# A routed mixture of experts behind a dense layer: gate logits of two chunks on VectorE, and a last f tile that ends tile by tile

### Which function is being tuned?

```python
# attention over 2 x 8 heads of 768 x 64, only between rows whose hash buckets agree; then, in float32:
x = np.ascontiguousarray(attn_out.transpose(0, 2, 1, 3)).reshape(B * S, H * D)      # 1536 x 512

def _moe_ref(x, w_in, w_out):                      # w_in 512 x 2048, w_out 2048 x 512
    h = x @ w_in
    g = h * (1.0 / (1.0 + np.exp(-h)))
    return (g @ w_out).astype(np.float32)

def _moe2_ref(x, w_skip, w_gate, w1, w2):          # w_gate 512 x 8, w1 8 x 512 x 1024, w2 8 x 1024 x 512
    skip_score = x @ w_skip
    do_compute = skip_score > 0
    out = x.copy()
    xc = x[do_compute]
    logits = xc @ w_gate
    e_idx = np.argmax(logits, axis=1)
    logits_s = logits - logits.max(-1, keepdims=True)
    probs = np.exp(logits_s)
    probs /= probs.sum(-1, keepdims=True) + 1e-09
    gate_w = probs[np.arange(len(xc)), e_idx]
    y = np.zeros_like(xc)
    for e in range(E):
        mask = e_idx == e
        h = np.maximum(xc[mask] @ w1[e], 0.0)
        y[mask] = gate_w[mask, None] * (h @ w2[e])
    out[do_compute] = xc + y
    return out.astype(np.float32)
```

### What was edited?

For chunks 0 and 1 TensorE makes no gate steps. The gate columns come by a broadcast DMA to all 128 partitions, with the rows in the eight experts' interleaved order, into half of `w2_raw`, and the skip row into `xs`. ScalarE copies one column at a time into one of two PSUM banks (`spread_gate_row`), and VectorE multiplies each of the four token tiles by it and sums along the row (`gate_dot`, `tensor_tensor_reduce`): nine columns, one in each of the first nine f tiles of the next chunk. The early load of the second half of `w2_raw` waits for the spreads that read it. In the last chunk, the closing f tile is ended token tile by token tile (`finish_tile`), each with its own signal, and copies, turns and logits of the tiles are woven between. VectorE's first three pieces of `w2_lo` now wait for the scattered rows. The diff is shown without blank lines, without the declarations of semaphores and the shorter argument list of `turn`.

```diff
@@ -40,6 +40,7 @@
 NT = N // P
 GROUPS = (slice(0, NT - TT), slice(NT - TT, NT))
+DOT_TILES = 10
 E, F2 = 8, 1024
@@ -259,6 +260,11 @@
         rank_ps = logit_ps[:, 64:64 + (NT + 1) * E].rearrange("p (t e) -> p t e", e=E)
         xst_ps, ht_ps, moe_ps = bank[0:2], [bank[2:4], bank[4:6]], bank[6:8]
+        gate_all = w2_raw[:, 1].rearrange("p n d -> p (n d)")
+        gate_rows = [gate_all.rearrange("p (d e) -> p d e", e=E)[:, :, e] for e in range(E)] + [xs[:, 0, 0:DM]]
+        products = [xs[:, 1 + i, 0:DM] for i in range(3)]
+        row_ps = (turn_ps, logit_ps)
         const_in, proj_in, wgs_in = sem("const_in"), sem("proj_in"), sem("wgs_in")
@@ -314,6 +322,7 @@
         w1_t = moe2_w1.rearrange("e (c p) f -> p (e c) f", p=P)
         w2_t = moe2_w2.rearrange("e (n p) d -> p (e n) d", p=P)
         out_t = out.rearrange("(b p j) d -> p b j d", p=P, j=KT)
+        gate_row = moe2_w_gate.rearrange("(o d) e -> o (d e)", o=1)
         def work_banks(p, idx):
@@ -486,8 +495,15 @@
             store_inverse(PAIRS - 1)
             spread_inverse(PAIRS - 1)
+            def load_gate_rows(i):
+                cols = bass.ds(i * DM, DM)
+                sp.dma_start(gate_all[:, cols], gate_row[:, cols].to_broadcast([P, DM])).then_inc(gate_in, 16)
             def early_loads(c, i):
+                if c == 0:
+                    load_gate_rows(i)
                 if c == NCH - 2:
                     sp.dma_start(w1_raw[:].rearrange("p s c f -> p (s c) f")[:, bass.ds(i, 1), :],
                                  w1_t[:, bass.ds(i, 1), :]).then_inc(early_in, 16)
@@ -497,13 +513,21 @@
             for c in range(NCH):
-                with sp.Fori(int(c == 0), FT // 2 - 1) as i:
-                    n = FT * c + 2 * i
-                    load_wi(n + 1, 2 * i + 1, 1)
-                    load_wo(n, 2 * i, 0)
-                    load_wi(n + 2, 2 * i + 2, 0)
-                    load_wo(n + 1, 2 * i + 1, 1)
-                    early_loads(c, i)
+                def load_tiles(begin, end):
+                    with sp.Fori(begin, end) as i:
+                        n = FT * c + 2 * i
+                        load_wi(n + 1, 2 * i + 1, 1)
+                        load_wo(n, 2 * i, 0)
+                        load_wi(n + 2, 2 * i + 2, 0)
+                        load_wo(n + 1, 2 * i + 1, 1)
+                        early_loads(c, i)
+                if c < NCH - 1:
+                    load_tiles(int(c == 0), FT // 2 - 1)
+                else:
+                    load_tiles(0, FT2 // 2)
+                    sp.wait_ge(gate_row_ready, 2 * E + 1)
+                    load_tiles(FT2 // 2, FT // 2 - 1)
                 n = FT * (c + 1) - 2
                 load_wi(n + 1, FT - 1, 1)
                 load_wo(n, FT - 2, 0)
@@ -512,6 +536,8 @@
                 load_wo(n + 1, FT - 1, 1)
                 early_loads(c, FT // 2 - 1)
                 if c == 0:
+                    load_gate_rows(0)
+                    sp.dma_start(xs[:, 0, 0:DM], moe2_w_skip.rearrange("(o d) -> o d", o=1).to_broadcast([P, DM])).then_inc(gate_in, 16)
                     continue
                 store_rows(c - 1)
@@ -728,19 +754,6 @@
                     last = pe.matmul(logit_ps[:, t * (E + 1):(t + 1) * (E + 1)], yt[:, buffer, d * P:(d + 1) * P],
                                      wgs[:, d, :], start=(d == 0), stop=(d == DT - 1))
                 return last
-            def gate_step(c, t):
-                n = TT * c + t
-                if t == 0:
-                    pe.wait_ge(logit_read, c + 1)
-                else:
-                    pe.wait_ge(turn_free, n)
-                    last = logit(t - 1, (n - 1) % 2)
-                if t < TT:
-                    turn(n, t, turn_ps)
-                else:
-                    last.then_inc(logit_full, 1)
             def ranks_of(g):
@@ -772,18 +785,7 @@
                 else:
                     pe.wait_ge(y_act, 2 * c)
                     pe.wait_ge(y_dve, 2 * c)
-                    if c == 1:
-                        pe.wait_ge(wgs_in, 32)
-                    gate_step(c - 1, 0)
                     project(n, True, False, 0)
-                    gate_step(c - 1, 1)
-                    hidden(n + 2, c, 0)
-                    gate_step(c - 1, 2)
-                    project(n + 1, False, False, 1)
-                    gate_step(c - 1, 3)
-                    hidden(n + 3, c, 1)
-                    gate_step(c - 1, 4)
-                    project(n + 2, False, False, 0)
                 def tiles(n):
                     hidden(n, c, 0)
@@ -792,25 +794,46 @@
                     project(n, False, False, 0)
                 last = c == NCH - 1
-                with pe.Fori(2 if c else 1, FT // 2 - last) as i:
+                with pe.Fori(1, FT // 2 - last) as i:
                     tiles(FT * c + 2 * i)
                 if last:
                     ranks_of(0)
                     tiles(FT * NCH - 2)
-                project(FT * c + FT - 1, False, True, 1)
-            for t in range(TT):
+                if not last:
+                    project(FT * c + FT - 1, False, True, 1)
+            def finish_tile(t):
+                rows = slice(t * P, (t + 1) * P)
+                pe.matmul(acc_ps[t][:], g_hi[:, 1, rows], wo_hi[:, 1, :], start=False, stop=False)
+                pe.matmul(acc_ps[t][:], g_hi[:, 1, rows], wo_lo[:, 1, :], start=False, stop=False)
+                pe.matmul(acc_ps[t][:], g_lo[:, 1, rows], wo_hi[:, 1, :], start=False, stop=True).then_inc(last_done, 1)
+            def last_turn(t):
                 pe.wait_ge(y_act if t % 2 == 0 else y_dve, 2 * (NCH - 1) + t // 2 + 1)
-                turn(NT - TT + t, t, last_turn_ps[t])
-            pe.wait_ge(logit_read, NCH)
-            for t in range(TT):
+                turn(NT - TT + t, last_turn_ps[t])
+            def last_logit(t):
                 if t % 2 == 0:
-                    pe.wait_ge(turn_free, NT - TT + t // 2 + 1)
+                    pe.wait_ge(turn_free, t // 2 + 1)
                 else:
                     pe.wait_ge(last_turned, t // 2 + 1)
-                last = logit(t, t)
-            last.then_inc(logit_full, 1)
+                return logit(t, t)
+            pe.wait_ge(wo_ready, FT * NCH + 2)
+            pe.wait_ge(g_ready, FT * NCH)
+            pe.wait_ge(wgs_in, 32)
+            finish_tile(0)
+            finish_tile(1)
+            last_turn(0)
+            finish_tile(2)
+            last_turn(1)
+            last_logit(0)
+            finish_tile(3)
+            last_turn(2)
+            last_logit(1)
+            last_turn(3)
+            last_logit(2)
+            last_logit(3).then_inc(logit_full, 1)
             ranks_of(1)
@@ -982,9 +1005,17 @@
             for h in (0, 1):
                 split_x(PAIRS // 2 - 1, PAIRS - 1, 1, h)
-            def turned_back(n, buffer, bank):
-                act.wait_ge(turn_full, n + 1)
-                act.copy(yt[:, buffer, :], bank[:]).then_inc(turn_free, 1)
+            def turned_back(t):
+                act.wait_ge(turn_full, t + 1)
+                act.copy(yt[:, t, :], last_turn_ps[t][:]).then_inc(turn_free, 1)
+            def spread_gate_row(k):
+                if k == 0:
+                    act.wait_ge(gate_in, 16 * (E + 1))
+                if k >= 2:
+                    act.wait_ge(dots_done, TT * (k - 1))
+                act.copy(row_ps[k % 2][:], gate_rows[k % (E + 1)]).then_inc(gate_row_ready, 1)
             def exponentials_of(g):
                 act.wait_ge(below_ready, g + 1)
@@ -993,14 +1024,13 @@
             for c in range(NCH):
                 last = c == NCH - 1
                 if c:
-                    n0 = TT * (c - 1)
-                    for j in range(4):
+                    for j in range(DOT_TILES):
                         f_tile(FT * c + j, FT // 2 * c + j // 2, j % 2, True)
-                        for t in {1: (0, 1), 2: (2, 3)}.get(j, ()):
-                            turned_back(n0 + t, t % 2, turn_ps)
+                        if j < E:
+                            spread_gate_row((E + 1) * (c - 1) + j + 1)
                     if last:
                         exponentials_of(0)
-                with act.Fori(2 if c else 1, FT // 2 - last) as i:
+                with act.Fori(DOT_TILES // 2 if c else 1, FT // 2 - last) as i:
                     for s in (0, 1):
                         f_tile(FT * c + 2 * i + s, FT // 2 * c + i, s, True)
                 if last:
@@ -1008,11 +1038,15 @@
                         f_tile(FT * NCH - 2 + s, FT // 2 * NCH - 1, s, False)
                     act.activation(table[:], cst[:, 0:1], ACT.Exp)
+                    break
                 act.wait_ge(out_done, FT * (c + 1) + 2)
                 for t in range(0, TT, 2):
                     act.copy(y[:, TT * c + t, 0:DM], acc_ps[t][:]).then_inc(y_act, 1)
+                spread_gate_row((E + 1) * c)
             for t in range(0, TT, 2):
-                turned_back(NT - TT + t, t, last_turn_ps[t])
```

(55 more changed lines are left out.)

### What did one profiled run look like?

The page is one execution under the profiler, slowest core; times in us unless marked ns, Lnnn a source line. Parts: engine busy times, 40 slices in busy tenths (PEclk is TensorE's granted clock), DMA queues, the critical chain, the costliest instruction groups (busy, mean ns, idle before and its releaser), DMA issues.

```text
span 683.3 us, 10961 instructions
## 1 busy us (share of the span) xinstructions
PE 639.3 (94%) x3420; PEld 567.0 (83%) x3420; DVE 343.8 (50%) x580; ACT 360.2 (53%) x564; POOL 376.2 (55%) x259
## 2 busy tenths in 40 slices
PE   4799999999999999899999999999999946999996
PEld 4689999999999998688878888878888746999995
DVE  6677768676776865433334233332332460464452
ACT  2266777777777787433335344344555330543450
POOL 3357889898989852655554355544555551222231
PEclk9599999999999999999999999999999966999999
DMA  6857778595878821433333343643444648799710
GB/s 146 175 114 167 166 175 188 136 234 123 206 168 180 191 71 34 125 98 95 104 120 113 121 155 123 193 136 118 148 139 144 217 159 293 273 372 321 249 60 23
DMA packets 96699, 108.86 MB, mean 159 GB/s; under 512 B 36739, under 2 KB 63587, under 8 KB 96672
## 3 DMA queue, kind: packets, MB, share of 16 engines
q1 hardware_dynamic: 95072, 105.42, 56.0%
q0 software_dynamic: 1600, 3.10, 1.2%
HBM read 73.88 MB, written 13.45 MB: 128 GB/s over the span
## 4 chain that ended last, share of the span: by engine, by line
PE 82%; DMA 6%; DVE 4%; issue 2%; ACT 2%; POOL 1%; SPq 1%; POOLq 0%; ACTq 0%; DVEq 0%
PE bank L706 18%; PE value_ps L643 12%; PE bank L830 9%; PE bank L842 6%; PE bank L715 6%; PE bank L717 6%; PE bank L716 6%; PE work_ps L604 5%; PE score_ps L622 4%; PE score_ps L625 4%; DMA q_lm<-shift_rows 2%; PE bank L728 2%; DVE half_max L1113 1%; PE work_ps L592 1%; DMA k_mask<-hi_rows 1%
## 5 line engine op out<-in xcount | busy, mean ns | idle before, releaser
L1386 POOL TENSOR_TENSOR probs_lo<-probs,probs_hi 128x772 fp32r<-128x772 f32 x84 | 159.7, 1904 | 47.7 <-ACT probs L914 47.5
L1419 POOL TENSOR_TENSOR wo_lo<-raw_rows,wo_hi 128x512 fp32r<-128x512 f32 x48 | 62.6, 1305 | 127.5 <-ACT wo_hi L969 127.5
L912 ACT ACTIVATE probs_hi<-score_ps 128x768 fp32r<-128x768 f32 x96 | 78.5, 817 | 62.7 <-PE score_ps L625 61.7
L1113 DVE TENSOR_REDUCE half_max<-work_ps 128x1 f32<-128x384 f32 x184 | 98.5, 553 | 24.4 <-PE work_ps L604 18.4
L1187 DVE TENSOR_TENSOR gf<-bank,sig 128x512 f32<-128x512 f32 x48 | 33.2, 692 | 138.6 <-ACT sig L973 138.6
L973 ACT ACTIVATE sig<-bank 128x512 f32<-128x512 f32 x48 | 28.7, 598 | 115.1 <-PE bank L706 115.1
L1415 POOL TENSOR_TENSOR wi_lo<-raw_rows,wi_hi 128x512 fp32r<-128x512 f32 x48 | 76.7, 1597 | 16.1 <-ACT wi_hi L935 12.3
L715 PE MATMUL bank<-wo_hi,g_hi 128*128 128x512 f32 x192 | 75.8, 395 | 2.7 <-DVE g_lo L1189 2.0
L914 ACT ACTIVATE probs<-score_ps 128x768 f32<-128x768 f32 x96 | 77.8, 810 | 0.0
L717 PE MATMUL bank<-wo_hi,g_lo 128*128 128x512 f32 x192 | 74.8, 390 | 0.0
L716 PE MATMUL bank<-wo_lo,g_hi 128*128 128x512 f32 x192 | 74.8, 389 | 0.0
(11 more groups left out here) (155 smaller groups left out, 1238.9 us busy)
## 6 DMA issues: line engine op xcount, KB each, us to landing
w_raw<-in_moe_w SPq DMA_DIRECT2D x8, 2048.0 KB, 9.5
raw_rows<-in_moe_w_in SPq DMA_DIRECT2D x48, 256.0 KB, 2.8
raw_rows<-in_moe_w_out SPq DMA_DIRECT2D x48, 256.0 KB, 2.6
w_raw<-in_moe_w SPq DMA_DIRECT2D x16, 512.0 KB, 3.9
w_more<-in_moe_w SPq DMA_DIRECT2D x4, 2048.0 KB, 9.1
q_hh<-hi_rows SPq DMA_DIRECT2D x32, 192.0 KB, 3.4
expert_rows<-pad_rows SPq DMA_DIRECT2D x19, 257.0 KB, 4.5
raw_q<-in_q SPq DMA_DIRECT2D x16, 192.0 KB, 4.3
```

Source lines behind the costliest of these rows:

```text
L912: act.activation(probs_hi[s % RING][:, :, 0:HALF], score_ps[s % 2][:, :, 0:HALF], ACT.Exp, scale=float(D) ** -0.5)
L1113: dve.tensor_reduce(half_max[a][:, x, h:h + 1], ps, AX.X, ALU.max).then_inc(work_free, 1)
L1386: pool.tensor_tensor(probs_lo[s % RING][:], probs[s % 2][:], probs_hi[s % RING][:].bitcast(F32), ALU.subtract).then_inc(probs_ready, 1)
```

### How long did it take before?

| what | value |
|---|---|
| median of three runs (lowest, highest) | 686.41 us (685.33, 687.14) |
| the profiled execution: its time, its span | 685.12 us, 683.3 us |
| mean granted TensorE clock of the span, as a share of full speed | 0.968 |
| TensorE busy | 639.3 us, 94% of the span |
| VectorE, ScalarE, GpSimd busy | 343.8, 360.2, 376.2 us |
| TensorE in the chain that ended last | 82% of the span |
| stretch 370.5 to 446.5 us (chunk 1): TensorE, VectorE, ScalarE, GpSimd busy | 76.0, 22.4, 30.5, 37.7 of 76 us |
| the same stretch: share of the DMA engines | 0.46 |
| stretch 550 to 570 us (between dense and expert stage): TensorE busy | 5.06 of 20 us |

### What did the forecast say?

The prediction took TensorE to set the pace in the dense stage, with VectorE still fitting. Terms of 9.3 + 1.7 + 1.7 = 12.7 us gave 673.7 us, near 674, range 671 to 680.

### Did it help?

The kernel now needs 1.8% less time.

The kernel after took 673.55 us (672.51 to 673.61, four runs) beside 685.87 us before: a ratio of 0.982, 95% interval 0.9805 to 0.9836, so 12.3 us faster (11.2 to 13.4). Its profiled execution took 673.61 us, with a span of 671.7 us. In a second comparison the ratio was 0.9818 (0.9804 to 0.9833).

What follows compares the result with a forecast made beforehand.

Steps and rivals of the forecast that it cites:

- gate work taken off TensorE: Dense stage, chunks 1 and 2: removing four tiles' gate products and three turns saves 4.6 us per chunk, 9.3 us in all.
- the woven end: End of the last chunk: first tile's copy begins about 2.1 us earlier, some turns and logits fall between closing matmuls; 1.7 us.
- the price of a product: Dense stage, VectorE: a 512-column product costs 0.69 us like gf, a tile with four 4.5 us against TensorE's 5.5 us.
- The strongest way to the other side: Dense stage: accumulating product takes about 1.3 us, tile 6.9 against 5.5 us, giving about 694 us; slower had chance 0.06.
- The scatter term: Row scatter: with VectorE's weight split moved behind it, two GpSimd scatters return from 1.72 us and more to 0.98; 1.7 us.

### Why was the prediction right?

The forecast was 674 us, range 671 to 680, from three terms: 9.3 us for gate work taken off TensorE in chunks 1 and 2, 1.7 us for the woven end, 1.7 us for two shorter scatters. Together 12.7 us. Measured: 673.55 us against 685.87 us, 12.3 us faster.

**The main cause is the gate work taken off TensorE.** The dense stage is bound by TensorE: it was busy for 76.0 of 76 us in a stretch of chunk 1, with VectorE busy for 22.4. Each piece of gate work stood in its queue between f tiles, 0.79 us for a tile's gate products and 0.49 us for a turn. With this part of the change alone the kernel was 9.6 us faster than before (8.4 to 10.8), and chunks 1 and 2 went from 93.54 and 90.94 us to 88.58 and 86.04 us, 4.9 us each. The forecast counted 4.6 us per chunk, four lots of gate products and three turns, and left out the first turn since it filled a wait for g_lo. That was right: after the change TensorE idles for 0.50 us in its place. The 0.3 us it missed is what it cost to switch: twelve matmuls behind a gate piece took 2.77 and 2.79 us (hidden) and 2.78 and 2.88 us (output), and 2.72 us without one.

**VectorE had the room, and the price of a product was right.** The forecast put a product at gf's 0.69 us and a tile at 4.5 us against TensorE's 5.5; the trace after shows one product every 0.61 us. With six products per f tile instead of four the time stayed the same (672.98 us); with eight, VectorE led the chain, an f tile took 6.23 us, and the kernel took 687.62 us. The strongest way to the other side was a product of 1.3 us, and with it 694 us. Such a price is real, but for another layout and for another reason than the accumulation. With ScalarE's copies of the gate rows in SBUF instead of PSUM, a product took 1.17 us on average, since it waited for GpSimd's splits, and the kernel took 681.2 us; with strided rows read from SBUF directly the kernel took 711.2 us.

**The scatter term was right.** It counted 1.7 us. GpSimd's last two scatters took 1.72 and 1.97 us beside VectorE's split of the second expert weight. The split's wait for the scattered rows, added alone to the kernel before, made them 0.98 us each and the kernel 1.8 us faster (1.1 to 2.5). Nothing is paid back, since the split ends 11 us ahead of the product that reads it.

**The end was counted too high.** The forecast's 1.7 us began from 4.48 us of serial gate products, read from one trace in which TensorE's granted clock fell from 1.00 to 0.50 partway through them. Another trace of the same code has them at a full clock in 3.49 us. At a full clock the woven end shortens the stretch up to the read of the last logits from 9.0 to 8.4 us, and over all traces from 9.3 to 8.5 us on average. Alone on the kernel before it gave 0.0 us (0.8 either way) and, timed again, 1.0 us faster (0.2 to 1.7); put back to the old end, the kernel after lost 2.3 us. About 1 us is borne out, with the share between order and clock open. That the sum still landed on the result is in part luck: the chunks gave 0.6 us more than counted, about what the end gave less. The parts barely touch each other: alone they add up to 9.6 + 1.8 + about 0.5 to 1 us, and together they gave 12.3.

### What carries over to other kernels?

Where one engine is busy without a gap and another half idle, each piece of side work in the full engine's queue costs its whole length, except where it fills a wait that would be there anyway; look for those waits before counting, and afterwards, since filling them by reordering is the next gain (joining the chunks so that the next hidden product covers the wait for g_lo gave 669.1 us). Before moving work to VectorE beside a busy GpSimd, ask where its two operands lie: with one in PSUM the 36 products per chunk were free, with both in SBUF the kernel took 8.6 us more. And read a short serial stretch at more than one execution, with its granted clock, before it becomes a term of a sum.

### What did the runs show of the hardware?

- A VectorE product whose operands both lie in SBUF and that starts during a GpSimd tensor_tensor took 1.8 us instead of 0.68: it waited until GpSimd's instruction ended (what was left of that, plus 0.54 to 0.57 us, for all 34 such products). With one operand in PSUM all 72 took 0.67 to 0.69 us under the same splits. The Trainium skill (SBUF — State Buffer, "Who interferes with whom") states both, contention of a VectorE instruction with two SBUF inputs with a GpSimd one that reads SBUF and none with at most one; the traces agree.
- GpSimd's indirect scatter took 1.72 and 1.97 us beside VectorE's tensor_tensor with both inputs in SBUF, and 0.98 us when that was made to wait. The first scatter of each kernel, which starts in the last 0.4 us of a g_lo (both inputs in SBUF too), took 1.38 us; all others took 0.97 to 0.99 us. The same section of the Trainium skill infers that such a tensor_tensor leaves descriptor generation alone. For this indirect scatter, which also reads its slots from SBUF, the measurement decides: it was slowed. Whether it waits with the reading of the slots or with the descriptors, no run here shows.
- Stride cost a factor of 2.0 on ScalarE and about 1.7 on VectorE: ScalarE's copy of a row with a stride of eight took 1.16 us against 0.58 us contiguous, and VectorE's product from SBUF 1.13 us against 0.68 us. The Trainium skill (SBUF — State Buffer, "Door 1: The DMA port swizzle (why `[64,N]` ≈ `[32,N]`)") says that an access which leaves a 16-byte line pays a penalty; the direction agrees.
- The clock of TensorE fell from 1.00 to 0.50 (2.4 to 1.2 GHz) within the serial gate products of one execution, at 551 us. TensorE had been busy for 4.5 of the 5 us up to 546 us, 2.3 of the next 3 us and the whole of the last 2 us. In another execution of the same end it had been busy for 2.3 of 3 us up to 550 us and for the 3 us after that, and the clock stayed at 1.00. What decides it was not found.
- After the idle stretch between dense and expert stage the granted clock was 0.50 when the expert stage began, in every trace. Its first 64 products took 8.97 to 10.14 us in the traces of this study, later groups of 64 took 7.30 us at 1.00, and the rest of the expert stage took 104.8 to 105.0 us in every trace. So the whole of the 1.2 us by which that stage moves between executions lies in those first products.
